# Attention without the block-diagonal kv: one o product per head on 64 rows, kv copied by ScalarE, loads on two queues

### What does this kernel compute?

```python
def _attn_ref(q, k, v, g_norm) -> np.ndarray:      # q, k, v: (8, 8, 576, 64)
    kv = np.einsum('bhsd,bhse->bhde', k, v)
    out = np.einsum('bhsd,bhde->bhse', q, kv)
    rms = np.sqrt(np.mean(out * out, axis=-1, keepdims=True) + 1e-06)
    return (out / rms * g_norm).astype(np.float32)

def reference(...):
    attn_out = _attn_ref(**attn_kwargs)
    B, H, S, D = attn_out.shape
    x = np.ascontiguousarray(attn_out.transpose(0, 2, 1, 3)).reshape(B * S, H * D)
    x = _moe_ref(x=x, **moe_kwargs)        # 8 experts 512 -> 1024 -> 512, top 1, weighted by two gates
    return _moe2_ref(x=x, **moe2_kwargs)   # 8 experts, each with room for 576 tokens
```

### What was edited?

- k loads and half of each q load stay on the SyncE queue; v loads and the other half of q are issued by ScalarE, in its own program order.
- ScalarE copies kv out of PSUM, in one instruction for both halves of the partitions. The kv tile is no longer block-diagonal: 64 + 16 columns for each pair of heads in place of 128 + 32, with the odd head on rows 64 to 127.
- The o product is made head by head: 8 products of 64 rows and 80 columns for a chunk in place of 4 of 128 rows and 160 columns. Even heads go to one bank and odd heads to the other. The gate product becomes 8 products of 64 rows and 16 columns in place of 4 of 128 rows and 32; the transpose of kv has 64 output rows in place of 128.
- ScalarE copies the transposed kv before the squares of its step, not after. VectorE reduces the gate terms a step later than it scales them. The zeroing of the block-diagonal tiles goes, and TensorE waits for the constants only at the step that needs them.

```diff
@@ load_heads (new)
+        def load_heads(eng, src, dst, b, n, s):
+
+            heads = slice(n * H // 2, (n + 1) * H // 2)
+            eng.dma_start(dst[:, heads, :], src[b, heads].rearrange("h (p c) d -> p h (c d)", c=CT)).then_inc(s, 16)
@@ sync
                     wait_pos(sp, s_kv, (b - 2) * 2 + n + 1)
-                    for src, dst in ((k, k_sb), (v, v_sb)):
-                        sp.dma_start(dst[b % 2][:, n * half:(n + 1) * half, :],
-                                     src[b, n * half:(n + 1) * half].rearrange("h (p c) d -> p h (c d)", c=CT)
-                                     ).then_inc(s_kvl[b % 2][n], 16)
+                    load_heads(sp, k, k_sb[b % 2], b, n, s_kvl[b % 2][n])
                 wait_pos(sp, s_q2, (b - 2) * CT)
-                sp.dma_start(q_sb[b % 3][:, :, :], q[b].rearrange("h (p c) d -> p h (c d)", c=CT)).then_inc(s_ql[b % 3], 16)
+                load_heads(sp, q, q_sb[b % 3], b, 0, s_ql[b % 3])
@@ tensor
-            pe.wait_ge(s_const, N_CONST)
             for s in range(STEPS_A):
                 b, i = divmod(s, CT)
+                if s == LAG_T:
+                    pe.wait_ge(s_const, N_CONST)
...
-                    for hp in range(HP):
-                        mm = pe.matmul(kt_ps[:, 0, hp * 4 * E:(hp + 1) * 4 * E], kvT[:, hp, :], gate_bd[:, hp, :],
-                                       start=True, stop=True)
+                    for head in range(H):
+                        rows = slice(head % 2 * D, (head % 2 + 1) * D)
+                        mm = pe.matmul(kt_ps[rows, 0, head // 2 * 2 * E:(head // 2 + 1) * 2 * E], kvT[0:D, head // 2, rows],
+                                       gate[:, head, :], start=True, stop=True)
...
-                    for hp in range(HP):
-                        mm = pe.matmul(o_ps[x % 2][0:PT, hp // 2, hp % 2 * (P + 4 * E):(hp % 2 + 1) * (P + 4 * E)],
-                                       qT[x % 2][:, hp, :], kvgb[e % 2][:, hp, :], start=True, stop=True)
+                    for head in range(H):
+                        rows, hp = slice(head % 2 * D, (head % 2 + 1) * D), head // 2
+                        mm = pe.matmul(o_ps[x % 2][0:PT, head % 2, hp * (D + 2 * E):(hp + 1) * (D + 2 * E)],
+                                       qT[x % 2][rows, hp, :], kvgb[e % 2][rows, hp, :], start=True, stop=True)
...
-                    pe.wait_ge(s_kvc, (e + 1) * 2)
+                    pe.wait_ge(s_kvc, e + 1)
                     wait_pos(pe, s_kgc, e)
                     for hp in range(HP):
-                        mm = pe.transpose(kt_ps[:, 0, hp * P:(hp + 1) * P], kvgb[e % 2][:, hp, 0:P], ident[:, :])
+                        mm = pe.transpose(kt_ps[0:D, 0, hp * P:(hp + 1) * P], kvgb[e % 2][:, hp, 0:D], ident[:, :])
@@ scalar
+            def load_v(b, n):
+                wait_pos(act, s_kv, (b - 2) * 2 + n + 1)
+                load_heads(act, v, v_sb[b % 2], b, n, s_kvl[b % 2][n])
+
+            def load_q(b):
+                wait_pos(act, s_q2, (b - 2) * CT)
+                load_heads(act, q, q_sb[b % 3], b, 1, s_ql[b % 3])
+
+            for b in range(2):
+                for n in range(2):
+                    load_v(b, n)
+                load_q(b)
+            load_q(2)
             for s in range(STEPS_A + 1):
+                b, i = divmod(s, CT)
+                if i % 3 == 0 and 0 <= b - (i == 0) < B - 2:
+                    load_v(b + 2 - (i == 0), 1 - i // 3)
+                if i == 0 and 3 <= b + 1 < B:
+                    load_q(b + 1)
+
+                e, c = at_step(s, LAG_T)
+                if e is not None and c == 0:
+                    act.wait_ge(s_kv, (e + 1) * 2)
+                    wait_pos(act, s_o, (e - 1) * CT)
+                    kvv = kv_ps[e % 2][:, 0, 0:HP * D].rearrange("p (n d) -> p n d", d=D)
+                    act.activation(kvgb[e % 2][:, :, 0:D], kvv, ACT.Copy).then_inc(s_kvc, 1)
...
+                e, c = at_step(s, LAG_T)
+                if e is not None and c == 0:
+                    act.wait_ge(s_kt, e + 1)
+                    wait_pos(act, s_kg, e)
+                    act.activation(kvT[0:D, :, :].rearrange("p a b -> p (a b)"), kt_ps[0:D, 0, :], ACT.Copy).then_inc(s_ktc, 1)
                 e, c = at_step(s, LAG_O)
...
-                e, c = at_step(s, LAG_T)
-                if e is not None and c == 0:
-                    act.wait_ge(s_kt, e + 1)
-                    wait_pos(act, s_kg, e)
-                    act.activation(kvT[:, :, :].rearrange("p a b -> p (a b)"), kt_ps[:, 0, :], ACT.Copy).then_inc(s_ktc, 1)
@@ vector
-            for i in range(2):
-                ch.inc(dve.memset(kvgb[i][:, :, :], 0.0))
-            ch.inc(dve.memset(gate_bd[:, :, :], 0.0))
...
-                    kvv = kv_ps[e % 2][:, 0, 0:HP * D].rearrange("p (n d) -> p n d", d=D)
-                    for n in range(2):
-                        rows = slice(n * D, (n + 1) * D)
-                        dve.tensor_copy(kvgb[e % 2][rows, :, n * D:(n + 1) * D], kvv[rows, :, :]).then_inc(s_kvc, 1)
...
-                    link(dve.tensor_tensor(lv, lv, rin[e % 2][:, :].unsqueeze(2).to_broadcast([PT, CT * H, 2 * E]), ALU.mult))
+                    dve.tensor_tensor(lv, lv, rin[e % 2][:, :].unsqueeze(2).to_broadcast([PT, CT * H, 2 * E]), ALU.mult).then_inc(s_lm, 1)
+
+                if e is not None and c == 3:
+                    dve.wait_ge(s_lm, e + 1)
                     dve.tensor_reduce(lgs[:, e * CT:(e + 1) * CT, :], lraw[e % 2][:, :, :].rearrange("p c (h n) -> p c n h", h=H),
                                       AX, ALU.add).then_inc(s_lgs, 1)
```

More of the change, by code:

```diff
@@ L194, in build @@
         payload2 = sb("payload2", [P, T1, 4], F16)
[L195 to L198, removed]
+        g_sb = sb("g_sb", [PT, D])
+        g_col = sb("g_col", [D, 1])
+        gate = sb("gate", [D, H, 2 * E])
+        wg_sb = sb("wg_sb", [D, H, 2 * E])
         wg2_sb = sb("wg2_sb", [P, KC, E])
@@ L236, in build @@
         s_rin = sem("inverse_ready")
+        s_lm = sem("logits_normed")
         s_lgs = sem("logits_summed")
@@ L314, in build @@
             xrow = [sbe(f"xrow{i}", [PT, CT, DM]) for i in range(2)]
-            kvgb = [sbe(f"kvgb{i}", [P, HP, P + 4 * E]) for i in range(2)]
+            kvgb = [sbe(f"kvgb{i}", [P, HP, D + 2 * E]) for i in range(2)]
             kvT = sbe("kvT", [P, HP, P])
-            rest_of_set("rest_of_high0", 2 * CT * DM + 2 * HP * (P + 4 * E) + HP * P)
+            rest_of_set("rest_of_high0", 2 * CT * DM + 2 * HP * (D + 2 * E) + HP * P)
             k_sb = [sbe(f"k_sb{i}", [PT, H, CT * D]) for i in range(2)]
@@ L461, in _ @@
         def _(sp):
-            half = H // 2
             for b in range(B):
@@ L542, in _ @@
             ch = Chain(pool, s_pool)
-            for n in range(2):
-                pool.dma_start(g_sb[:, n, :], g_norm.rearrange("(a d) -> a d", a=1).to_broadcast([PT, D])).then_inc(s_cload, 16)
+            pool.dma_start(g_sb[:, :], g_norm.rearrange("(a d) -> a d", a=1).to_broadcast([PT, D])).then_inc(s_cload, 16)
             with nc.allow_non_contiguous_dma(reason="small gate weights"):
[L546 to L549, removed]
+                pool.dma_start(g_col[:, :], g_norm.rearrange("(d a) -> d a", a=1)).then_inc(s_cload, 16)
+                pool.dma_start(wg_sb[:, :, 0:E], w_gate.rearrange("(h d) e -> d h e", d=D)).then_inc(s_cload, 16)
+                pool.dma_start(wg_sb[:, :, E:2 * E], w_og.rearrange("(h d) e -> d h e", d=D)).then_inc(s_cload, 16)
                 pool.dma_start(wg2_sb[:, :, :], w_gate2.rearrange("(c p) e -> p c e", p=P)).then_inc(s_wgl, 16)
@@ L661, in _ @@
                     if i == 0:
-                        wait_pos(pe, s_kvc, (b - 1) * 2)
+                        wait_pos(pe, s_kvc, b - 1)
                     for n in range(i * H, (i + 1) * H):
@@ L675, in _ @@
                     if e == 0:
-                        pe.wait_ge(s_gbd, 2)
-                    for hp in range(HP):
-                        mm = pe.matmul(kt_ps[:, 0, hp * 4 * E:(hp + 1) * 4 * E], kvT[:, hp, :], gate_bd[:, hp, :],
-                                       start=True, stop=True)
+                        pe.wait_ge(s_gbd, 1)
+                    for head in range(H):
+                        rows = slice(head % 2 * D, (head % 2 + 1) * D)
+                        mm = pe.matmul(kt_ps[rows, 0, head // 2 * 2 * E:(head // 2 + 1) * 2 * E], kvT[0:D, head // 2, rows],
+                                       gate[:, head, :], start=True, stop=True)
                     mm.then_inc(s_kg, 1)
@@ L958, in o_cols @@
             def o_cols(x, first, n):
-                return (o_ps[x % 2][0:PT, :, 0:2 * (P + 4 * E)].rearrange("p a (b n) -> p a b n", b=2)[:, :, :, first:first + n])
+                return (o_ps[x % 2][0:PT, :, 0:HP * (D + 2 * E)].rearrange("p a (b n) -> p a b n", b=HP)[:, :, :, first:first + n])
             def first_high():
@@ L979, in _ @@
                     if c == 0:
-                        act.wait_ge(s_ql[e % 3], (e // 3 + 1) * 16)
```

(28 more changed lines are left out.)

### Where does the old version spend its time?

How to read it: one execution, slowest core, us unless ns; L and a number is a source line. 1 busy time by engine, 2 the same in 40 slices (tenths; PEclk the granted TensorE clock), 3 DMA queues, 4 the chain that set the end, 5 groups by cost and what they waited for, 6 DMA issues and landing times.

```text
span 1428.7 us, 21805 instructions
## 1 busy us (share of the span) xinstructions
PE 1261.0 (88%) x7584; PEld 1011.1 (71%) x7584; DVE 985.4 (69%) x2334; ACT 437.6 (31%) x785; POOL 386.7 (27%) x323
## 2 busy tenths in 40 slices
PE   5988816999799999999999317999999999999996
PEld 4877715788688888888887215677777777777884
DVE  1576695477576777777668687788878888886521
ACT  1655531222122222222222021242333323233421
POOL 2244334955450724536000001020111111111110
PEclk9999956999999999999999658999999999999998
DMA  9999226698322342433110031323232232414100
GB/s 215 239 260 306 97 71 221 201 347 288 93 101 81 127 122 79 155 102 106 45 46 23 8 118 34 126 64 130 82 118 90 102 109 81 137 51 147 45 30 19
DMA packets 70887, 172.07 MB, mean 120 GB/s; under 512 B 11624, under 2 KB 30136, under 8 KB 70144
## 3 DMA queue, kind: packets, MB, share of 16 engines
q1 hardware_dynamic: 46576, 108.61, 25.4%
q0 software_dynamic: 12112, 39.87, 8.8%
q10 hardware_dynamic: 12096, 22.19, 4.7%
HBM read 129.42 MB, written 41.23 MB: 119 GB/s over the span
## 4 chain that ended last, share of the span: by engine, by line
PE 71%; DVE 9%; DMA 7%; POOL 6%; issue 4%; ACT 1%; SPq 1%; POOLq 0%; ACTq 0%; DVEq 0%
PE bank L738 52%; PE bank L810 4%; PE bank L756 4%; POOL w_lo L575 3%; DMA xst<-x_rows,tok_i 2%; PE bank L866 2%; PE o_ps L700 2%; DMA x_sorted<-xst 2%; PE bank L803 2%; DMA v_sb<-in_v 1%; POOL xrow L583 1%; POOL w_hi L573 1%; PE bank L793 1%; DMA w_sb<-in_moe_w 1%; PE kv_ps L666 1%
## 5 line engine op out<-in xcount | busy, mean ns | idle before, releaser
L1359 DVE SCALAR_TENSOR_TENSOR bank<-bank,factor,wg2b 128x512 f32<-128x512 f32 x336 | 254.5, 758 | 10.4
L1325 DVE TENSOR_TENSOR hT_lo<-bank,hT_hi 128x512 fp32r<-128x512 f32 x150 | 96.4, 684 | 169.1 <-ACT hT_hi L1059 168.1
L1016 ACT ACTIVATE h<-bank 128x512 f32<-128x512 f32 x166 | 99.3, 599 | 315.8 <-PE bank L738 311.7
L738 PE MATMUL bank<-w_hi,xT_hi 128*128 (+1 forms) x600 | 175.9, 415 | 11.5 <-POOL w_lo L575 8.3
L738 PE MATMUL bank<-w_lo,xT_hi 128*128 (+1 forms) x600 | 174.4, 406 | 0.0
L630 POOL DMA_INDIRECT xg<-y_rows,gat_i x40 | 40.1, 1003 | 495.4 <-DVE sca_i L1482 382.3
L738 PE MATMUL bank<-w_hi,xT_lo 128*128 (+1 forms) x600 | 167.9, 401 | 0.0
L738 PE MATMUL bank<-w_hi,hT_hi 128*128 (+1 forms) x600 | 159.8, 408 | 4.8 <-DVE score L1362 3.3
L738 PE MATMUL bank<-w_lo,hT_hi 128*128 (+1 forms) x600 | 158.6, 401 | 0.0
L738 PE MATMUL bank<-w_hi,hT_lo 128*128 (+1 forms) x600 | 155.7, 398 | 0.0
L575 POOL TENSOR_TENSOR w_lo<-w_sb,w_hi 128x1024 fp32r<-128x1024 f32 x56 | 134.2, 2397 | 4.5
(11 more groups left out here) (257 smaller groups left out, 1808.9 us busy)
## 6 DMA issues: line engine op xcount, KB each, us to landing
w_sb<-in_moe_w SPq DMA_DIRECT2D x112, 512.0 KB, 6.0
y_rows<-y ACTq DMA_DIRECT2D x43, 256.0 KB, 2.9
x_sorted<-xst SPq DMA_DIRECT2D x41, 260.0 KB, 6.1
xg<-x_sorted ACTq DMA_DIRECT2D x41, 260.0 KB, 2.7
k_sb<-in_k SPq DMA_DIRECT2D x16, 576.0 KB, 14.5
v_sb<-in_v SPq DMA_DIRECT2D x16, 576.0 KB, 17.2
q_sb<-in_q SPq DMA_DIRECT2D x8, 1152.0 KB, 20.7
x_rows<-xrow POOLq DMA_DIRECT2D x16, 576.0 KB, 7.7
```

Source lines behind the costliest of these rows:

```text
L738: mm = pe.matmul(ps, a[:, i % chunks, :], b[:, i % chunks, cols], start=(i == 0), stop=(i == 3 * chunks - 1))
L1016: act.activation(h[:, half * HALF:(half + 1) * HALF], h_ps[half][:, :], ACT.Copy if short else ACT.Relu).then_inc(s_h, 1)
L1325: dve.tensor_tensor(hT_lo[:, half * 4:(half + 1) * 4, :].rearrange("p a b -> p (a b)"), th_ps[half][:, :], hT_hi[:, half * 4:(half + 1) * ...
L1359: ch.link(dve.scalar_tensor_tensor(out=prod_ps[:, :], in0=y1_ps[t % 2][:, :], scalar=factor[:, t:t + 1], in1=wg2b[:, e, :], op0=ALU.mult, ...
```

### How long did it take before?

| what | value |
|---|---|
| time, median of 3 runs | 1431.72 us (1431.23 to 1437.77) |
| profiled execution: time / span | 1430.42 us / 1428.7 us |
| granted TensorE clock, mean | 0.941 |
| busy: PE, DVE, ACT, POOL | 1261.0, 985.4, 437.6, 386.7 us |
| k, v and q loads, stores of x rows | 16 x 576 KB, 16 x 576 KB, 8 x 1152 KB; 16 x 576 KB |
| first and last kv product | 8.6 us, 156.0 us |
| last o chunk of the attention scaled | about 183 us |
| routing done, first rows gathered | 224 us |

### Faster or slower?

Change in run time: +1.8%.

The change makes the kernel slower: 1458.83 us (median of 4 runs, 1446.43 to 1466.21) against 1433.37 us for the kernel before (median of 4, 1431.23 to 1437.77), a ratio of 1.0183 with a 95% interval of 1.014 to 1.0225. That is 1.8% slower, clear of the noise. The forecast was 1419 us.

| time, us | 1446.43 | 1451.71 | 1465.95 (profiled) | 1466.21 |
|---|---|---|---|---|
| mean granted clock | 0.902 | 0.892 | 0.882 | 0.879 |

What follows compares the result with a forecast made beforehand. TensorE was taken to set the attention's pace, with transfers limiting the gain. About 1.8 us in each of seven batches gave 1431.7 - 12.6 = 1419.1 us, other effects cancelling or unchanged; range 1405 to 1432 us.

Steps and rivals of the forecast that it cites:

- The o product keeps its columns, and twice the weight loads and the overlap cancel: o product: 8 x 80 streamed columns for 4 x 160; doubled weight loads and overlapping heads taken as cancelling.
- TensorE waits 1.75 us for the kv copy behind VectorE, and that goes: Start of a batch: most of TensorE's 1.75 us wait goes once the copy is off VectorE.
- the forecast 1.8: Per batch, about 1.8 us: most of the 1.75 us kv copy wait, some of the 0.44 us transposed kv wait.
- a gain of 12.6 us: Attention: about 1.8 us saved in each of seven batches, all of it on the path.
- What limits the gain is transfers: Attention: 4.7 MB a batch at 250 GB/s is 18.9 us, about a batch's length; slack not much beyond the gain.
- Loads never hold TensorE up before: Attention in the kernel before: no TensorE waits for loads, so transfers have slack to use.
- Weight loads without overlap, 1462 us: o product: up to 2.16 us a chunk for 1.25, 43 us over 48 steps; slower by over 0.5%: 0.13.

### Why was the prediction wrong?

**The main cause, which the prediction left out: TensorE ran the attention at 1.2 GHz and no longer got back to 2.4.** With o products on 64 rows, 16 kv instructions that the change did not touch took 1.60 us for 0.97, and a batch 25.1 us for 18.5. Over the attention TensorE's busy time for its kv, q, o and gate products and the transposes of kv rose from 160.8 to 210.3 us in the traces, and its waits before them fell from 37.2 to 18.6. Three results show that the rows do it. The kernel before with nothing changed but the o and gate products, split onto 64 rows, took 1459.46 us. The changed kernel with the same 8 o products on all 128 rows, half of them zeros, took 1430.65. Two unread products more in each chunk gave 1427.14 us on 128 rows and 1512.76 on 64, from 1458.83 for the change.

**"The o product keeps its columns, and twice the weight loads and the overlap cancel": this is the step that failed.** The prediction put the whole effect of the split at nothing, on every product. Measured, the lower clock that came with it took the o products of the attention from 65.5 to 75.3 us, the kv products from 50.9 to 74.9 and the q products from 28.2 to 43.3. At the full clock the step would have erred the other way: 16 half-row instructions took 0.91 us in the timeline and the 8 full ones before 1.25, so the overlap won. That the overlap is real shows in the 16 instructions on all rows, 1.51 us. The Trainium skill, in "TensorEngine Tiling (Array Packing)", Key Properties, says that different tiles can load weights and multiply in parallel; the trace agrees with 0.91 against 1.51 us. The error is that every cost was read at the clock of the kernel before, as if the clock were not itself a result of the work.

**"TensorE waits 1.75 us for the kv copy behind VectorE, and that goes": right, but not the whole way to the end.** With all of the change except the row split, the two long steps of a batch shrank from 8.74 to 7.14 us, 1.6 of the forecast 1.8. The kernel took 1427.86 us, a ratio to before of 0.9965 with an interval of 0.9915 to 1.0015, so a gain of 12.6 us did not show in the median, though two of the four runs took 1421.13 and 1421.88 us. In the profiled run, the slowest at 1436.13 us, TensorE's waits for the kv copy and for the transposed kv fell from 14.3 to 4.0 us in the attention. But its waits before the q products rose from 3.5 to 14.4 us and those before the kv products, for loads above all, from 17.6 to 21.1. Three times, at 47, 91 and 146 us, it also worked at the lower clock for 5 to 10 us behind a wait. So what it gained at the kv copy it lost elsewhere.

**"What limits the gain is transfers": likely, but by the stores and not tested.** With all of the change except the row split, VectorE waited 12.4 us for the stores of x rows, against 3.9 before. One wait of 8.6 us held up ScalarE and then TensorE, for 6.9 us. The changed kernel with two full-row products added to a chunk shows the same chain: 16.4 us of waits for the stores, the longest 8.4, and 6.0 us of it passed on to TensorE. The share of time that the DMA engines were busy stood at 1.08 from 60 to 100 us there, as before. No run took this limit away. "Loads never hold TensorE up before" was misread: TensorE waited 7.1 us for the load of v before 26.17 us, and it came out of that wait at half speed.

**"Weight loads without overlap, 1462 us": near the measured time, by the wrong mechanism.** It wanted 2.16 us for a chunk of o. The chunk took 1.57 us, at half the clock, and 1.51 on all rows at the full clock. The price came from 8 gate instructions with weights of 128 x 128, 135 ns each; 16 o instructions with weights of 128 x 96 and 80 columns took 94 ns each.

**The start is not the cause.** The kernel before also ran at about half speed up to 37 us, after a wait for loads, and lost the clock again after a stretch in which TensorE was 64% busy. It came back after 11 us of work and after about 4. With the new loads, the kv copy on ScalarE and the moved wait for the constants, but without the split, the kernel took 1427.86 us. The Trainium skill, in "TensorE: Matmul & The Clock Gate", What's actually happening, says that the clock gate is set by how busy the engine has been recently, and that busy means 2.4 GHz. The kernel before fits that. The changed kernel does not: TensorE was busy 25.00 of 25 us at 0.50. The measurement decides: counted as busy in the trace is not enough.

What stays open is how the rows count: how many are filled, or the steady change from one half to the other. Half-row products do not forbid the full clock: they were still there in the kernel with two full-row products added, which ran at it. With the products split and nothing else changed the full clock came back once, around 102 us, held through six chunks of o on half of the rows, and was lost after a wait of 2.03 us for the kv copy. So the split mainly cost the way back. A split of only some heads was not tried. The changed kernel's four runs, of which one was traced, spread over 20 us along with their mean clock, so it may have come back in some of them.

### What carries over to other kernels?

Before cutting float32 products to half of the rows, ask what is left to keep TensorE's clock up: a product that is cheaper at 2.4 GHz lost 25 us here, because every product of the attention then ran at 1.2. An instruction that the change does not touch is the quickest gauge: if its mean time moves, the clock has moved, and costs read from the old rows no longer hold. Zeros in the unused rows are not always waste.

### What did the runs show of the hardware that was not expected?

- Adding work made the kernel faster: two unread products of 128 rows and 160 columns in each of 48 chunks, 35.8 us busy, brought 1458.83 us down to 1427.14. On 64 rows they brought it up to 1512.76.
- Products on the two halves of the rows, to two banks, overlap: 16 instructions of 80 columns in 0.91 us, against 1.51 on all rows.
- The full clock can be kept by work that did not bring it back: with the products split and nothing else changed, half-row chunks took 0.91 us from 104 to 116 us, and 1.57 us for the rest of the attention.
- The column of the granted clock can be wrong for a long time. In the same kernel it reads 1.00 from 40 to 100 us, where the o products took 1.57 us, which is the lower level:

```profile
80.00:100.00 20.00, 20.00 (x188) 17.36 (x188) 10.82 (x19) 9.50 (x23) 7.21 (x8) 1.00 0.64 160
```

The durations are the surer witness. The mean clock of that run, 0.915, must then be too high, and so may be the 0.965 and 0.969 of two other runs of that kernel, which took 1468.43 and 1460.75 us. In the traced run of the change itself the column and the durations agree.
